# Attention, routed experts and a dense layer in one program: reordered start and change of stage, and expert weights in 512 KB chunks

## The edit

Ahead of the attention, the scores of the first unit are computed in three passes (high by high, low by high, high by low) over both heads, the fillers before them are 2 and 3 fewer, the expert embedding is loaded after the queries, and some small VectorE work moves to later units. In the last pair the second head's probabilities are transposed earlier, the last units use other PSUM banks, and the ranking of the fourth group goes ahead of two outputs. At the change of stage, slots 0 and 1 have a row buffer each, the first 128 rows of `x_sorted` are zeroed early, the rows of experts 2 to 7 are zeroed after slot 0's row has arrived, the unread matmuls are 31 and 3 where they were 34 and 7, the first product starts with its high parts, and slot 1's row is transposed inside slot 0's first product. Besides, the expert weights that come in beside the attention are loaded 512 KB in each of pairs 1 to 10 (two chunks at pair 0), where 1 MB was loaded in pairs 0, 2, 4, 6, 8 and 10.

```diff
@@ -62,7 +62,7 @@
 LAST = 3
-WARM, WARM_SPLIT = 34, 7
+WARM, WARM_SPLIT = 31, 3
 FILL = 8
@@ -203,6 +203,9 @@
         assert place[0] <= nc.sbuf_usable_end, (place[0], nc.sbuf_usable_end)
+        place[0] = work_at + 4 * XC
+        x_row1 = at("x_row1", [P, XC])
+        assert place[0] <= work_at + 4 * DC * GN
         place[0] = x_at
...
@@ -341,7 +348,18 @@
         def turn_bank(n, j):
-            return {2: 1, 3: 2, 4: 0}.get(j, OUT_BANK) if n == PAIRS - 1 else OUT_BANK
+            return {1: QK_BANK, 2: 1, 3: 2, 4: 0}.get(j, OUT_BANK) if n == PAIRS - 1 else OUT_BANK
+
+        def s_bank(n, j, h):
+
+            return S_BANK[1] if n == PAIRS - 1 and is_tail(n, j) else S_BANK[h]
+
+        def is_last(n, j):
+            return isinstance(n, int) and (n, j) == (PAIRS - 1, UNITS - 1)
+
+        def m_bank(n, j):
+
+            return S_BANK[1] + 1 if is_last(n, j) else M_BANK
         def unit_after(n, j, k):
...
@@ -401,6 +435,23 @@
             eng.dma_start(dst.rearrange("p (j n) -> p j n", j=src.shape[1]), src).then_inc(piece_in[c // 2 % 2], 16)
+        def load_chunk(eng, e, c):
+
+            src = pieces_src(e, c - c % 2)
+            cols = src.shape[1] * src.shape[2] // 2
+            if src.shape[1] == 2:
+                src = src[:, c % 2, :]
+                dst = stage[:, c % 4, :]
+            else:
+                src = src[:, c % 2 * 2:c % 2 * 2 + 2, :]
+                dst = stage[:, c % 4, :].rearrange("p (j n) -> p j n", j=2)
+            assert cols == WCHUNK
+            eng.dma_start(dst, src).then_inc(chunk_in[c % 4], 16)
+
+        def pieces_before(e, c):
+
+            return e * 32 + 16 * (c // 4 + 1) - 48
+
         def q_parts(n):
...
@@ -510,15 +561,20 @@
                     spread_k(sp, n + 1, 1 - par)
-                    if n in (2, 4, 6, 8, 10):
+                    if n == 2:
+                        sp.wait_ge(blank_in, 16)
+                    if 1 <= n <= PIECES + 2:
                         if n > 2:
                             sp.wait_ge(piece_lo, n - 2)
-                        load_pieces(sp, *((0, n) if n < PIECES else (1, n - PIECES)))
+                        load_chunk(sp, (n + 1) // PIECES, (n + 1) % PIECES)
                     if n:
...
                     if n == 0:
-                        load_pieces(sp, 0, 0)
+                        load_chunk(sp, 0, 0)
+                        load_chunk(sp, 0, 1)
+                        sp.wait_ge(blank_ready, 1)
+                        sp.dma_start(x_sorted[0:P, :], stage[:, 3, 0:XC]).then_inc(blank_in, 16)
                 if n + 3 < PAIRS:
@@ -537,6 +593,8 @@
             for e in range(EXPERTS):
+                if e == 2:
+                    sp.wait_ge(xs_in, 16)
                 row = sp.value_load(zero_at[0:1, e:e + 1], min_val=0, max_val=EXPERTS * CAP)
@@ -592,13 +650,19 @@
                     .then_inc(route_const, 1)
+            nc.gpsimd.memset(stage[:, 3, 0:XC], 0.0).then_inc(blank_ready, 1)
+
             def split_pieces(e, par, first, last):
...
                     src = stage[:, c % 4:c % 4 + 2, :].rearrange("p c n -> p (c n)")
-                    pool.wait_ge(piece_in[c // 2 % 2], e * 32 + 16 * (c // 4 + 1))
+                    if isinstance(e, int) and e == 1 and c < 4:
+                        pool.wait_ge(chunk_in[c], 48)
+                        pool.wait_ge(chunk_in[c + 1], 48)
+                    else:
+                        pool.wait_ge(piece_in[c // 2 % 2], pieces_before(e, c))
                     nc.gpsimd.tensor_scalar(hi, src, 1.0, 1.0, ALU.mult, ALU.mult).then_inc(piece_hi, 2)
...
@@ -736,24 +802,46 @@
                 return last
+            def opening_scores():
+
+                queries, keys = q_parts(0), k_parts(0)
+                order = ((0, 0), (1, 0), (0, 1))
+                for a, (q, k) in enumerate(order):
+                    if a == 0:
+                        pe.wait_ge(split_hi, GROUPS_PREP)
+                    else:
+                        pe.wait_ge(split_lo, 1 if a == 1 else GROUPS_PREP)
+                    for h in range(2):
+                        rows = slice(h * HEAD, (h + 1) * HEAD)
+                        for s in range(2):
+                            first = s * HALF - h * TAIL
+                            parts = [(0, HALF, first)] if first >= 0 else [(0, TAIL, MAIN * P), (TAIL, HALF, 0)]
+                            for i, (lo, hi, at_k) in enumerate(parts):
+                                last = mm(bank[:, S_BANK[h] + s, lo:hi], queries[q][rows, 0:P],
+                                          keys[rows, k, at_k:at_k + hi - lo], a == 0 and i == 0,
+                                          a == 2 and i == len(parts) - 1)
+                        if a == 2:
+                            last.then_inc(scores_ready, 1)
+
             def scores(n, par, half, j, h):
                 if j == 0 and h == 0:
-                    if n:
-                        pe.wait_ge(q_spread[par], spreads(n))
-                        pe.wait_ge(k_spread[par], spreads(n))
-                    else:
-                        pe.wait_ge(split_lo, GROUPS_PREP)
+                    pe.wait_ge(q_spread[par], spreads(n))
+                    pe.wait_ge(k_spread[par], spreads(n))
                 if not (static(n) and j == 0):
                     last_no = tile_no(*last_main(n, j), 1) if h else tile_no(*before(n, j))
+                    if n == PAIRS - 1 and j == 0:
+                        last_no = tile_no(*last_main(n, j), 1)
+                    elif n == PAIRS - 1 and j == 1:
+                        last_no = tile_no(n, 0) if h else tile_no(n - 1, MAIN)
                     pe.wait_ge(probs_ready, last_no + 1)
...
                 for s in range(2):
-                    dst = bank[:, S_BANK[h] + s, 0:HALF]
+                    dst = bank[:, s_bank(n, j, h) + s, 0:HALF]
                     jobs = []
...
@@ -786,31 +874,34 @@
                 pe.wait_ge(probs_ready, tile_no(n, j, heads_of(n, j)[-1]) + 1)
-                if not static(n) or j >= 2:
+                if is_last(n, j):
+                    pass
+                elif not static(n) or j >= 2:
                     pe.wait_ge(outT_ready, UNITS * n + j - 1)
...
                     pe.wait_ge(split_lo, GROUPS_PREP + len(SECOND_BANKS))
-                turn(bank[:, M_BANK, P:2 * P], probs[(UNITS * n + j) % 2][:, MAIN * P:WIDE]).then_inc(probs_turned, 1)
+                turn(bank[:, m_bank(n, j), P:2 * P], probs[(UNITS * n + j) % 2][:, MAIN * P:WIDE]).then_inc(probs_turned, 1)
             def values(n, par, half, j, buf):
...
                 pe.wait_ge(probsT_ready, turn_no(n, j, 2) + 1)
-                if not (static(n) and j == 0):
+                if not (static(n) and j == 0) and not is_last(n, j):
                     pe.wait_ge(outT_ready, UNITS * n + j)
+                b = m_bank(n, j)
                 tail = probsT[buf][:, 2 * MAIN * P:2 * SEQ]
...
                         for h in range(2):
-                            last = mm(bank[h * HEAD:(h + 1) * HEAD, M_BANK, 0:P], vraw[par][:, c, h, :],
+                            last = mm(bank[h * HEAD:(h + 1) * HEAD, b, 0:P], vraw[par][:, c, h, :],
                                       probsT[buf][:, (h * MAIN + c) * P:(h * MAIN + c + 1) * P] if c < MAIN else tail,
...
                     for c in range(CHUNKS):
-                        last = mm(bank[:, M_BANK, 0:P], vraw[par][:, c + c // MAIN, :, :].rearrange("p h d -> p (h d)"),
+                        last = mm(bank[:, b, 0:P], vraw[par][:, c + c // MAIN, :, :].rearrange("p h d -> p (h d)"),
                                   probsT[buf][:, c * P:(c + 1) * P] if c < MAIN else tail, c == 0, c == CHUNKS - 1)
...
@@ -867,8 +959,11 @@
                     turn_last_keys(n, j)
+                    if not more:
+                        turn_probs(n, j, 1)
+                        turn_out(n, UNITS - 3)
                     values_before(n, par, half, j)
-                    if not is_tail(n, j):
+                    if more and not is_tail(n, j):
                         turn_probs(n, j, 1)
@@ -892,19 +987,17 @@
                 prep(0, 0, 0, g, FIRST_BANKS[g])
-            busy(FILL)
-            scores(0, 0, 0, 0, 0)
-            scores(0, 0, 0, 0, 1)
+            busy(FILL - 3, S_BANK[1] + 1)
+            opening_scores()
             for g, b in enumerate(SECOND_BANKS):
...
             last_pair = PAIRS - 1
-            turn_out(last_pair, UNITS - 3)
             values(last_pair, 1, PAIRS // 2 - 1, UNITS - 1, 1)
+            rank(3)
             turn_out(last_pair, UNITS - 2)
-            rank(3)
             turn_out(last_pair, UNITS - 1)
...
@@ -933,12 +1027,18 @@
                 return e, pe.snap((e % 2) * (2 * WHALF))
-            def first(half_at, s):
-                for c in range(DC):
+            def first(i, half_at, s):
+                hi, lo = turned_of(i)
+                jobs = [(n3, c) for c in range(DC) for n3 in range(3)]
+                if static(i) and s == 0:
+
```

(124 more changed lines are left out.)

31 lines of the change are left out of this document (16 added, 15 removed).

## What the kernel has to compute

```python
scores = scale * np.matmul(q, k.transpose(0, 1, 3, 2))
thresh = np.max(scores, axis=-1, keepdims=True) - tau
attn = np.exp(np.where(scores >= thresh, scores, -1e9) - scores.max(-1, keepdims=True))
attn = attn / (np.sum(attn, axis=-1, keepdims=True) + 1e-09)
x = np.matmul(attn, v)                       # as tokens x 512
...
logits = normalised(x) @ normalised(expert_emb).T / moe_tau
expert_idx = np.argmax(logits, axis=1)       # probs: softmax of the logits
h = np.maximum(x[mask] @ w1[e], 0.0)         # for each expert e, 512 -> 1024
out[mask] = gate_w[mask, None] * (h @ w2[e]) # 1024 -> 512
...
h = x @ w_in                                 # 512 -> 2048
g = np.maximum(h, 0.0) + alpha * np.minimum(h, 0.0)
return g @ w_out                             # 2048 -> 512
```

## Where the time went without the edit

| | us |
|---|---|
| Time, median of 3 runs (1034.29 to 1036.34) | 1034.76 |
| The profiled execution's own time | 1037.3 |
| Its span | 1035.6 |
| TensorE (PE) busy | 1014.5 (98%) |
| VectorE (DVE) busy | 527.6 (51%) |
| ScalarE (ACT) busy | 391.7 (38%) |
| GpSimd (POOL) busy | 337.2 (33%) |
| Stretch 10.80 to 31.00: PE busy of 20.20, granted clock 0.92 | 18.80 |
| Stretch 331.00 to 340.70: PE busy of 9.70, clock 1.00 | 6.14 |
| Stretch 340.70 to 355.00: PE busy of 14.30, clock 0.91 | 11.24 |
| Stretch 355.00 to 363.60: PE busy of 8.60, clock 0.94 | 7.61 |
| Stretch 363.60 to 614.00: PE busy of 250.40, clock 1.00 | 250.37 |

### One profiled run, no edit

How to read it: one execution, slowest core, us unless ns; L and a number is a source line. 1 busy time by engine, 2 the same in 40 slices (tenths; PEclk the granted TensorE clock), 3 DMA queues, 4 the chain that set the end, 5 groups by cost and what they waited for, 6 DMA issues and landing times.

```text
span 1035.6 us, 19609 instructions
## 1 busy us (share of the span) xinstructions
PE 1014.5 (98%) x6574; PEld 893.2 (86%) x6575; DVE 527.6 (51%) x1203; ACT 391.7 (38%) x814; POOL 337.2 (33%) x445
## 2 busy tenths in 40 slices
PE   8999999999999799999999999999999999999997
PEld 7889998998898678888888889999999899999996
DVE  5888888888887322222222227543444344444442
ACT  5777777777775122222223224221111111211111
POOL 2223344222112887799775451010010000100101
PEclk9999999999999999999999999999999999999999
DMA  5866866777652654466545344000000000000000
GB/s 119 195 169 141 201 182 160 202 176 179 157 140 77 232 190 157 166 207 204 182 152 190 100 162 145 32 32 31 1 31 31 2 29 30 30 0 0 31 1 30
DMA packets 103504, 116.39 MB, mean 112 GB/s; under 512 B 70268, under 2 KB 70300, under 8 KB 102916
## 3 DMA queue, kind: packets, MB, share of 16 engines
q1 hardware_dynamic: 88308, 87.52, 30.8%
q10 hardware_dynamic: 10976, 13.67, 4.2%
q0 software_dynamic: 4144, 14.20, 3.7%
HBM read 68.53 MB, written 18.82 MB: 84 GB/s over the span
## 4 chain that ended last, share of the span: by engine, by line
PE 95%; DVE 2%; DMA 1%; issue 1%; ACT 1%; POOL 0%; POOLq 0%; DVEq 0%
PE bank L701 83%; PE bank L704 13%; DMA x_sorted<-X,pos 0%; DVE probs L1344 0%; DVE neg_max L1336 0%; DMA x_row<-x_sorted 0%; ACT probs L1111 0%; POOLq L86 0%; DVE q_st L1361 0%; POOL out L694 0%; DVE k_st L1365 0%; DVE xT_lo L1591 0%; ACT o_row L1300 0%; ACT q_st L1127 0%; DVE q_lo L1361 0%
## 5 line engine op out<-in xcount | busy, mean ns | idle before, releaser
L701 PE MATMUL bank<-x_hi,ring 128*128 128x384 f32 x768 | 210.5, 337 | 0.0
L701 PE MATMUL bank<-ring,g_hi 128*128 128x512 f32 x576 | 179.1, 392 | 0.0
L1277 ACT ACTIVATE g_hi<-act 128x384 fp32r<-128x384 f32 x96 | 50.4, 525 | 298.6 <-DVE act L1687 296.1
L604 POOL TENSOR_TENSOR ring<-stage,ring 128x2048 fp32r<-128x2048 f32 x32 | 147.2, 4598 | 4.7
L701 PEld LDWEIGHTS bank<-x_hi,ring 128*128 128x128 f32 x768 | 140.2, 188 | 3.5
L1684 DVE TENSOR_SCALAR neg<-bank,alpha_col 128x384 f32<-128x384 f32 x96 | 59.2, 616 | 150.9 <-PE bank L701 150.9
L701 PE MATMUL bank<-x_lo,ring 128*128 128x384 f32 x384 | 128.9, 336 | 0.0
L1336 DVE TENSOR_REDUCE neg_max<-bank 128x1 f32<-128x576 f32 x144 | 104.3, 753 | 42.4 <-PE bank L701 41.3
L1111 ACT ACTIVATE probs<-bank,neg_max 128x576 f32<-128x576 f32 x144 | 103.2, 742 | 54.8 <-DVE neg_max L1336 54.8
L701 PEld LDWEIGHTS bank<-ring,g_hi 128*128 128x128 f32 x576 | 106.8, 188 | 18.7 <-DVE g_lo L1635 0.3
L701 PE MATMUL bank<-k_st,q_st 128*128 128x288 f32 (+5 forms) x696 | 114.7, 306 | 3.3 <-DVE probs L1344 1.8
(11 more groups left out here) (183 smaller groups left out, 1418.1 us busy)
## 6 DMA issues: line engine op xcount, KB each, us to landing
stage<-in_moe_w SPq DMA_DIRECT2D x32, 1024.0 KB, 5.3
k_st<-k_both SPq DMA_DIRECT2D x60, 288.0 KB, 4.6
x_row<-x_sorted ACTq DMA_DIRECT2D x23, 296.0 KB, 2.9
y_sorted<-y_row ACTq DMA_DIRECT2D x21, 256.5 KB, 2.7
q_st<-q_hi SPq DMA_DIRECT2D x30, 160.0 KB, 2.8
q_st<-q_lo SPq DMA_DIRECT2D x30, 160.0 KB, 2.8
qraw<-in_q SPq DMA_DIRECT2D x16, 256.0 KB, 3.2
vraw<-in_v SPq DMA_DIRECT2D x16, 256.0 KB, 4.8
```

Of the source, the lines that this page charges most:

```text
L604: nc.gpsimd.tensor_tensor(lo, src, hi.bitcast(F32), ALU.subtract).then_inc(piece_lo, 2)
L701: return nc.tensor.matmul(dst, lhsT, rhs, start=start, stop=stop)
L1277: nc.scalar.activation(g_hi[f % 3][:, :], act2[f % 2][:, :], ACT.Copy).then_inc(g_hi_ready, 1)
```

## A guess before measuring

The prediction took TensorE to bound the kernel, busy 1014.5 of 1035.6 us. Gains of 1.5 us at the start and 3.3 at the change of stage, nothing elsewhere, summed to 4.8 us: 1030.0 us, range 1027.6 to 1032.3.

## On the chip

The changed kernel takes 1027.05 us, the median of 4 runs (1026.0 to 1027.32), against 1034.54 us of the kernel before in the same comparison.

A forecast was written before the change was run, and what follows sets the result against it.

The forecast's parts named there:

- the change of stage: Stretch from the last values to slot 1: earlier transposes, zeroing, fewer unread matmuls, no idle before slot 1; together 3.3 us.
- the 512 KB chunks: Expert weight loads beside the attention: same bytes under a saturated TensorE, so no gain.
- the way to a slower kernel: 512 KB loads in every pair delay the spreading of keys 0.6 us in each of ten pairs: 1036; slower 0.03.
- The start: First scores in three passes, 0.7 us, plus less waiting that may avoid part of the clock's drop; together 1.5 us.
- scatters start sooner, from the last pair's scores: Last pair: transposing the second head earlier removes 0.87 us idle for ScalarE; ranking and scatters follow about 1.0 us sooner.
- last scatter to row load's issue: Change of stage: shares the 0.3 us claimed for zeroing that no longer competes with the row load.
- row load's issue to its transposes: Change of stage: shares the same 0.3 us claimed for zeroing that no longer competes with the row load.
- transposes to the first product: 3 unread matmuls instead of 7 start the first product about 1.7 us sooner; half comes back by clock: 0.9 us.
- first product to slot 2's transposes: Idle 1.03 us before slot 1 goes, its row being loaded and transposed ahead; 1.1 us with its slow start.
- The 3 dropped matmuls of the 34 end in idle time: Unread matmuls at the change of stage: dropping 3 of the 34 gives nothing.
- At that lower clock, so half comes back: First product starts about 1.7 us sooner but at 1.2 GHz, so only 0.9 us is gained.
- The zeroing no longer competes with the row load: Change of stage: zeroing traffic no longer slows the row load, 0.3 us.

## Review

### Why the prediction was wrong, and in which steps

The main cause of the gain is the change of stage. The kernel before was traced twice. Against its two traces, the stretch from the scores in the last pair to the transposes of slot 2 became 4.8 and 6.3 us shorter (from 53.24 and 54.76 to 48.44 us), where I had summed 3.3. It comes from scatters that start 2.2 us sooner, a row load that follows the last of them 1.3 to 1.4 us sooner, fewer unread matmuls ahead of the first product (0.85 to 1.7 us), and a first product without a gap behind it (1.4 to 1.75 us). The second cause is the attention, 2.7 us shorter (from 281.2 to 278.6 us), where I had put nothing. The places where I looked for a gain were right; these two are why the time fell below the range. No run undid the new start, slot 1's own row buffer or the order of the first product by itself, so what they gave is read from the traces of the whole change.

**The step that failed first: the 512 KB chunks, put at nothing.** I argued that the bytes are the same and TensorE is saturated. It was not saturated at two places. With 1 MB loads the ninth pair waited for its keys in all three traces (two of the kernel before and one of the changed kernel with 1 MB loads: 0.49, 1.18 and 0.77 us of idle time in the row of its first scores), and the thirteenth in two of them (0.65 and 0.58 us); with 512 KB loads neither waited in any of seven. The reason is the queue of SyncE, the engine that issues: with scatters beside it, the last spreading of keys was issued 22.3 to 24.0 us after a 1 MB load and 20.1 to 21.6 us after a 512 KB load. A 1 MB load without scatters, ahead of the eleventh pair, gave 19.6 to 20.2 us and no wait, so it takes both. With the chunks alone on the kernel before, the time fell by a ratio of 0.9987 (0.9978 to 0.9996) and the attention by 1.5 us; with the chunks undone in the changed kernel the attention grew by 2.0 us. The wait was printed in the first trace of before, as 0.49 us of idle time with no engine named as its releaser, and I left it out. The undoing does not show in the time: 1027.17 us against 1027.05. What I named as the way to a slower kernel, loads that delay the keys, is real, but it worked in the kernel before and the change took it away.

**A further 0.7 us of the attention** lies in its last pairs: from the group of ten scores at 304.12 us of the trace before to that at 318.93 it took 14.81 us, 14.80 with the chunks alone, and 14.10 in the changed kernel. Of it 0.44 us is idle time for VectorE's probabilities ahead of the scores at 315.57 us of the trace before, which the changed kernel does not have. What the change touches there is the banks and waits at the entry of the last pair, which I had not put into the sum. With TensorE's order in that pair undone the attention stayed at 278.61 us, so it is not that order; no run undid the banks and waits, so they remain argued.

**The start was sized about right, in part by luck.** I had 1.5 us: 0.7 for computing the first scores in three passes, and the rest for a clock that would fall less. The traces fall in two sorts by whether the values after the third scores ran at the lower clock (2.3 to 2.4 us) or not (1.31 us or near it). At the lower clock the start went from 37.71 to 36.43, 36.29 and 36.21 us, 1.3 to 1.5 us; one more trace, with 24 unread matmuls, had 38.23 us, which was not followed up. At the upper clock 36.61 and 35.64 us stand against 35.04, 35.17 and 35.04, 0.5 to 1.6 us. The clock's fall there comes and goes between executions of either kernel, so the part that I gave it was not the change's. The changed order won the whole of the 1.3 to 1.5 us at the lower clock: already the second scores came 1.35 us sooner (14.87 to 13.52).

**The change of stage was mis-sized.** The measured figures are differences of the two traces of before and the changed one:

| term | forecast | measured |
|---|---|---|
| scatters start sooner, from the last pair's scores | 1.0 | 2.2 (19.26 and 19.27 to 17.05) |
| last scatter to row load's issue | part of 0.3 | 1.4 and 1.3 (5.08 and 4.93 to 3.66) |
| row load's issue to its transposes | part of 0.3 | 0.5 and 0.7 lost (3.43 and 3.24 to 3.97) |
| transposes to the first product | with the clock 0.9 | 1.7 and 0.85 (3.27 and 2.40 to 1.55) |
| first product to slot 2's transposes | 1.1 | 1.75 and 1.4 (18.59 and 18.28 to 16.84) |

The terms add up with one small loss: the last scatter gained 0.2 us less than the first. Only the 0.9 us is met in one trace, and there not for the reason that I gave (below). Of the 2.2 us, 1.6 is TensorE's order in the last pair: with it undone the scatters start at 18.69. For the last row of the table I had counted the idle 1.03 us ahead of slot 1 and a slow start; the trace after shows TensorE busy without a gap from 349.5 to 363.4 us, 13.9 us of 13.9.

**"The 3 dropped matmuls of the 34 end in idle time" was wrong.** It held in the trace before, where TensorE had 3.06 us to spare. In the changed kernel the row comes sooner, and the unread matmuls ran at a granted clock of 0.73, so 31 of them took 9.82 us, more than 34 had taken. They ended last: the transposes began 3.97 us after the row load's issue, against 2.8 where they waited for the row. With 34 and 7 of them the change of stage took 1.15 us more, and with 24 it took 1.7 us less; their times, 1028.51 and 1025.92 us, go the same way, but their ratios to the kernel before overlap the changed kernel's. That is also where the better order of the last pair went: undone, the scatters start 1.6 us later and the time stays at 1026.97 us, since the wait for the unread matmuls goes (and the 31 took 8.90 us in that trace instead of 9.82).

**"At that lower clock, so half comes back" was wrong.** The matmuls behind the transposes were to be 4 fewer at 0.44 us each, and I expected the first product to start at 1.2 GHz in return. In the changed kernel the clock was at 1.00 from the first product on, and its first eight matmuls took 2.12 us. The clock had fallen earlier: it was 0.50 from 334.10 us, right behind 2.49 us in which TensorE waited for VectorE's ranking, still 0.50 under the unread matmuls until 339, and 1.00 from 341 us on. In the second trace of the kernel before it was low there too (9.56 us for the 34, granted clock 0.82 in that stretch) and up again for the 7, which took 1.87 us. In the first trace it held through the 34 and the 3 us of waiting and fell only behind them (0.50 from 353 to 354 us), so that the 7 took 3.06 us. I had built a term on one execution's clock.

**"The zeroing no longer competes with the row load" was right, and worth nothing here.** With all eight transfers that zero rows of `x_sorted` issued at once, the transposes waited for the row until 3.57 us after its load's issue, against 2.82 and 2.84 us in two traces where the later ones are delayed and the row arrives last. In the changed kernel the unread matmuls end 3.97 us after the issue and cover this: with all eight at once it took 1026.83 us. The gain lies ahead of the issue, 1.3 to 1.4 us from the last scatter to it; the delayed zeroing has no part in that (3.67 us without the delay, 3.66 with it), and its cause is open. Putting back the wait for the first zeroing transfer gives 0.3 us of it. What goes with it is how the last scatter and the first zeroing lie to each other: in both traces of before the zeroing is issued 0.85 us ahead of the last scatter and the row load follows 5.08 and 4.93 us after the scatter, and with the chunks alone it is 0.84 and 5.09 us; in the changed kernel it is 0.23 us ahead and 3.66 us follow; with 24 unread matmuls it is 0.45 us behind it and 3.29 us follow. The Trainium skill, in DMA: Bandwidth & Descriptors under Queues, rings and completion order, says that a transfer's semaphore increment lands only after every earlier write of the same DMA engine, across its queues. By that rule a scatter is told complete only after the zeroing writes that are ahead of it, which agrees with the order of these numbers; no run here moved the first zeroing alone, so it is argued and not shown.

The sum by the second trace of before, whose own time of 1034.72 us is near the median: start 0.2 (a trace at the upper clock against one at the lower), attention 2.7, change of stage 4.8, together 7.7 us of span, where 7.5 us were timed.

### What to carry to other kernels

Work that nobody reads, put in to hold the clock, has a length in time that nearly doubles when the clock falls (here from 0.235 to 0.44 us each). Ahead of a transfer, size it so that it ends before the transfer lands in the slow case too, or it takes back what is won upstream. Loads of no urgency delay urgent ones even when the bytes fit, by making the issuing engine's queue late: look for small transfers whose issue takes long and for idle time of the busy engine without a releaser. And take a second trace of the kernel before where a term rests on a clock or a wait of one stretch.

### What the runs showed of the hardware

- What is ahead in the queue, and the scatters beside it, set how long SyncE took to issue small transfers. Two loads of 16 KB took 1.34 us to issue in a quiet stretch. With scatters beside them they took 3.9 to 4.3 us behind a 1 MB load and 1.4 to 2.4 us behind a 512 KB load ahead of the ninth pair, but 2.9 to 3.2 us against 3.9 to 4.3 us ahead of the thirteenth, where behind the 1 MB load the loads of values in front of them had taken the time (4.86 us in the kernel before, 1.45 us in the changed one). The sum over the queue, from the weight load to the last spreading of keys, was 22.3 to 24.0 against 20.1 to 21.6 us and told the two sizes apart in all ten traces.
- A row of 128 tokens loaded beside zeroing transfers arrived 3.2 to 3.6 us after its issue (four traces), and 2.8 us after it with the later six held back (two traces).
- Unread matmuls without a gap did not always run at the upper clock: in the changed kernel the granted clock was 0.73 over 9.8 us of them, behind a stretch with 5.89 us busy of 8.40. Nor did the use just before settle it: the two traces of the kernel before had 4.92 us busy of 8.38 and 4.94 of 8.40 ahead of them, and the granted clock in them was 1.00 and 0.82. The Trainium skill, in TensorE: Matmul & The Clock Gate, Part 1: The HAM clock gate, says that a busy TensorE is given 2.4 GHz and an idle one 1.2 GHz by what it did recently, and that where the transition falls varies between runs. The traces agree: the first 34 took 8.00 us in one execution of the kernel before and 9.56 us in another.
